# High and low weight parts side by side in a two-MLP kernel on one core

### What is the reference?

```python
qn = q / (np.linalg.norm(q, axis=1, keepdims=True) + 1e-06)      # q, k, v: 1 x 6016 x 256
kn = k / (np.linalg.norm(k, axis=1, keepdims=True) + 1e-06)
s = kn.transpose(0, 2, 1) @ qn / tau                             # 256 x 256, over the channels
a = softmax(s)
x = (v @ a).reshape(6016, 256)
h = x @ moe_w_in;   x = (h * np.cos(h)) @ moe_w_out              # 256 -> 2048 -> 256
h = x @ moe2_w_in;  y = (h * (1.0 / (1.0 + np.exp(-h)))) @ moe2_w_out
```

### Which lines change?

In all weight tiles of the MLPs the index for high and low moves from the outermost place to the innermost. A high part of 128 words, which lay in 128 neighbouring words, now lies in every second word of 256, with the low part between. Weight loads read it so, ScalarE and VectorE write it so, and the transfers of `w_scr` move the same bytes as before. `w1in_hi` and `w1in_lo` (used in `fold`, as moving operands) and the activations keep their layout.

```diff
-    w_scr = [nc.dram_tensor(f"w_scr{k}", [P, 2, 7, 2, P], F32, kind="Internal").ap() for k in range(2 * STEPS)]
+    w_scr = [nc.dram_tensor(f"w_scr{k}", [P, 7, 2, P, 2], F32, kind="Internal").ap() for k in range(2 * STEPS)]
...
-            h1w = [sb(f"h1w{s}", [P, 2, 7, 2, P], F32R, stack=first_mlp) for s in range(STEPS)]
-            w1out = [sb(f"w1out{s}", [P, 2, 4, C], F32R, stack=first_mlp) for s in (3, 2, 1, 0)][::-1]
+            h1w = [sb(f"h1w{s}", [P, 7, 2, P, 2], F32R, stack=first_mlp) for s in range(STEPS)]
+            w1out = [sb(f"w1out{s}", [P, 4, C, 2], F32R, stack=first_mlp) for s in (3, 2, 1, 0)][::-1]
...
-            w_split = sb("w_split", [P, 2, 7, 2, P], F32R, stack=first_mlp)
+            w_split = sb("w_split", [P, 7, 2, P, 2], F32R, stack=first_mlp)
...
-            kind[s] = sb(f"{'h2w' if kind is h2w else 'o2w'}{s}", [P, 2, 7, 2, P], F32R)
+            kind[s] = sb(f"{'h2w' if kind is h2w else 'o2w'}{s}", [P, 7, 2, P, 2], F32R)
...
+        def out_piece(m, low):
+            return w1out[m - PIECES][:, :, :, low].rearrange("p f c -> p (f c)")
...
-                    nc.scalar.activation(h1w[f][:, 0, to, :, :], wr[f][:, slots, :, :],
+                    nc.scalar.activation(h1w[f][:, to, :, :, 0], wr[f][:, slots, :, :],
                                          ACT.Copy).then_inc(h1w_hi_ready, 1)
...
-                    nc.scalar.activation(w_split[:, 0, :, :, :], w_form[:, 1:8, :, :],
+                    nc.scalar.activation(w_split[:, :, :, :, 0], w_form[:, 1:8, :, :],
...
-                    nc.vector.tensor_tensor(w_split[:, 1, :, :, :], w_form[:, 1:8, :, :], w_split[:, 0, :, :, :],
+                    nc.vector.tensor_tensor(w_split[:, :, :, :, 1], w_form[:, 1:8, :, :], w_split[:, :, :, :, 0],
                                             ALU.subtract).then_inc(w_form_ready, 1)
...
-                    nc.vector.tensor_tensor(h1w[f][:, 1, to, :, :], wr[f][:, slots, :, :], h1w[f][:, 0, to, :, :],
+                    nc.vector.tensor_tensor(h1w[f][:, to, :, :, 1], wr[f][:, slots, :, :], h1w[f][:, to, :, :, 0],
                                             ALU.subtract).then_inc(h1w_ready[f], 1)
...
-                        mm = three_passes(banks[:, to, j, 0:n], wt[:, 0, w - 1, j, :], wt[:, 1, w - 1, j, :],
+                        mm = three_passes(banks[:, to, j, 0:n], wt[:, w - 1, j, :, 0], wt[:, w - 1, j, :, 1],
...
-                            mm = three_passes(banks[:, x_bank(t, d), half, 0:n], w1out[s][:, 0, f, cols],
-                                              w1out[s][:, 1, f, cols], g_hi[:, slot, j, 0:n], g_lo[:, slot, j, 0:n],
+                            mm = three_passes(banks[:, x_bank(t, d), half, 0:n], w1out[s][:, f, cols, 0],
+                                              w1out[s][:, f, cols, 1], g_hi[:, slot, j, 0:n], g_lo[:, slot, j, 0:n],
...
-                            mm = three_passes(banks[:, at, half, 0:n], o2w[s][:, 0, w - 1, j, :],
-                                              o2w[s][:, 1, w - 1, j, :], g_hi[:, place, j, 0:n],
+                            mm = three_passes(banks[:, at, half, 0:n], o2w[s][:, w - 1, j, :, 0],
+                                              o2w[s][:, w - 1, j, :, 1], g_hi[:, place, j, 0:n],
```

More of the change, by code:

```diff
@@ L269, in piece @@
             part = m % PIECES
-            if m < PIECES:
-                return w[:, part % KC, part // KC * WP:(part // KC + 1) * WP]
-            return w.rearrange("p f c -> p (f c)")
+            return w[:, part % KC, part // KC * WP:(part // KC + 1) * WP]
+        def out_piece(m, low):
+            return w1out[m - PIECES][:, :, :, low].rearrange("p f c -> p (f c)")
         with nc.Block() as block:
@@ L409, in split_piece @@
                     act.wait_ge(w_landed[m % 4], 16 * (m // 4 + 1))
-                    hi = piece(w1in_hi, m) if m < PIECES else piece(w1out[m - PIECES][:, 0, :, :], m)
+                    hi = piece(w1in_hi, m) if m < PIECES else out_piece(m, 0)
                     nc.scalar.activation(hi, w_raw[:, m % 4, :], ACT.Copy).then_inc(w_hi_ready, 1)
@@ L719, in split_piece @@
                     else:
-                        hi = piece(w1out[m - PIECES][:, 0, :, :], m)
-                        lo = piece(w1out[m - PIECES][:, 1, :, :], m)
+                        hi, lo = out_piece(m, 0), out_piece(m, 1)
                     nc.vector.tensor_tensor(lo, w_raw[:, m % 4, :], hi, ALU.subtract).then_inc(w_lo_ready, 1)
```

### What does the profiler show before the change?

One profiled execution on the slowest core, in us unless ns is written; L12 is line 12 of the kernel. 1 busy time (PEld: TensorE's weight loads), 2 busy tenths in 40 slices (PEclk: granted clock), 3 DMA queues, 4 the chain that ended last, 5 costly groups with the idle time before them and its releaser, 6 DMA issues. The chain is left out here.

```text
span 1082.6 us, 21169 instructions
## 1 busy us (share of the span) xinstructions
PE 1041.7 (96%) x8718; PEld 1034.2 (96%) x8718; DVE 957.0 (88%) x1061; ACT 803.8 (74%) x871; POOL 0.8 (0%) x7
## 2 busy tenths in 40 slices
PE   7976899999999999999999899999999999999998
PEld 7965899999999999999999899999999999999998
DVE  7977898999999998999887389999999999999986
ACT  7757777787887877878766478877877877876764
POOL 0000000000000000000000000000000000000000
PEclk9988899999999999999999999999999999999999
DMA  8820001213123033033135510011011011001000
GB/s 287 299 65 1 20 1 60 81 47 127 32 97 127 15 113 127 1 127 115 57 116 195 235 45 10 31 41 40 1 40 40 2 40 40 16 25 35 21 21 15
DMA packets 18285, 76.03 MB, mean 70 GB/s; under 512 B 1808, under 2 KB 5904, under 8 KB 16144
## 3 DMA queue, kind: packets, MB, share of 16 engines
q1 hardware_dynamic: 18192, 74.72, 19.5%
HBM read 47.71 MB, written 27.00 MB: 69 GB/s over the span
## 5 line engine op out<-in xcount | busy, mean ns | idle before, releaser
L1078 PE MATMUL banks<-g_hi,w1out 128*128 128x256 f32 (+1 forms) x768 | 214.8, 280 | 0.0
L1079 PE MATMUL banks<-g_lo,w1out 128*128 128x256 f32 (+1 forms) x768 | 214.6, 279 | 0.0
L1080 PE MATMUL banks<-g_hi,w1out 128*128 128x256 f32 (+1 forms) x768 | 214.5, 279 | 0.0
L1078 PE MATMUL banks<-xf_hi,h1w 128*128 128x256 f32 (+1 forms) x672 | 191.3, 285 | 22.6 <-ACT banks L455 13.8
L1078 PE MATMUL banks<-g_hi,o2w 128*128 128x256 f32 (+1 forms) x672 | 187.3, 279 | 3.7 <-DVE g_lo L869 2.2
L1078 PE MATMUL banks<-xf_hi,h2w 128*128 128x256 f32 (+1 forms) x672 | 188.0, 280 | 2.3 <-ACT s_part L463 1.6
L1079 PE MATMUL banks<-xf_lo,h1w 128*128 128x256 f32 (+1 forms) x672 | 189.6, 282 | 0.0
L1080 PE MATMUL banks<-xf_hi,h1w 128*128 128x256 f32 (+1 forms) x672 | 189.5, 282 | 0.0
L1079 PE MATMUL banks<-xf_lo,h2w 128*128 128x256 f32 (+1 forms) x672 | 187.5, 279 | 0.0
L1080 PE MATMUL banks<-xf_hi,h2w 128*128 128x256 f32 (+1 forms) x672 | 187.5, 279 | 0.0
L1080 PE MATMUL banks<-g_hi,o2w 128*128 128x256 f32 (+1 forms) x672 | 186.9, 278 | 0.0
(11 more groups left out here) (119 smaller groups left out, 2320.0 us busy)
## 6 DMA issues: line engine op xcount, KB each, us to landing
w_scr<-w_split SPq DMA_DIRECT2D x8, 1792.0 KB, 9.3
qk_raw<-qk SPq DMA_DIRECT2D x23, 512.0 KB, 4.6
h2w<-w_scr SPq DMA_DIRECT2D x4, 1792.0 KB, 8.1
o2w<-w_scr SPq DMA_DIRECT2D x4, 1792.0 KB, 8.3
form<-v_tiles SPq DMA_DIRECT2D x11, 512.0 KB, 5.1
x_scr<-xo SPq DMA_DIRECT2D x11, 512.0 KB, 3.0
form<-x_scr SPq DMA_DIRECT2D x11, 512.0 KB, 4.1
y_tiles<-xo SPq DMA_DIRECT2D x11, 512.0 KB, 5.0
```

The costliest lines, as they stand in the source:

```text
L1078: nc.tensor.matmul(out, w_hi, m_hi, start=start, stop=False, skip_group_check=True)
L1079: nc.tensor.matmul(out, w_hi, m_lo, start=False, stop=False, skip_group_check=True)
L1080: return nc.tensor.matmul(out, w_lo, m_hi, start=False, stop=stop, skip_group_check=True)
```

### How fast was the old version?

| what | before |
|---|---|
| measured time, median | 1085.84 us |
| profiled execution: its span | 1082.6 us |
| TensorE matmuls, busy | 1041.7 us (96%), x8718 |
| TensorE weight loads, busy | 1034.2 us (96%), x8718 |
| VectorE, busy | 957.0 us (88%) |
| ScalarE, busy | 803.8 us (74%) |
| granted TensorE clock, 200 to 560 us and 640 to 1000 us | 1.00 |
| granted TensorE clock, 60 to 100 us and 100 to 200 us | 0.87 and 0.93 |

### What did the forecast say?

The prediction took TensorE as the bound, its matmuls each bringing a weight load. It summed 1085.8 us + 0 for the 8352 MLP matmuls + 1 for the splits = 1087 us, with a range of 1081 to 1105 us.

### What happened to the run time?

New time over old: 1.0264, so slower.

The changed kernel takes 1120.26 us, the median of three runs (1118.09 to 1121.79), against 1085.84 us: ratio 1.0264, 95% interval 1.0221 to 1.0307. It is slower by 34 us.

What follows compares the result with a forecast made beforehand.

Steps and rivals of the forecast that it cites:

- no change being the likeliest case: Whole kernel: a time within 1% of the kernel before, given a chance of 0.66.
- That TensorE is the bound: Where the change acts: TensorE is busy 96% of the span, and the chain of waits runs through it.
- The wider tiles hide it with 7 ns to spare: MLP matmuls of 256 columns: they start 118 ns apart, which hides a weight load of 111 ns.
- A load over every second word should still fit: plus 0: MLP weight loads: memory feeds the moving operand 256 words in 118 ns, so 8352 matmuls get no longer.
- The splits: plus 1 us: Splits of h1w on ScalarE and VectorE: strided writes a tenth longer add 1.6 us, 1 us on the path.
- The way to the slower side: MLP weight loads: stepping slows each beyond the spare 7 ns; a quarter slower, 139 ns, adds 175 us, giving 1260 us.
- Slower by over 1%: Whole kernel: a time over 1% longer than the kernel before, given a chance of 0.30.

Runs made afterwards that it cites:

- run 13: Not a label, part of "run 13 times": the kernel before, unchanged, run 13 times on the same chip as four of the experiment kernels; 1086.71 us.

### Why was the prediction wrong?

The forecast was 1087 us, no change being the likeliest case; measured were 1120.26 us. The main cause: a weight load that takes every second word is 6 to 7 ns longer (118 against 111 ns where loads set the pace, 195 against 188 ns in its record), and the TensorE stream of matmuls with 256 columns then runs at 120.0 ns from start to start instead of 115.4 on average. With such loads alone, on the old layout and with wrong weights, the kernel took 1119.59 us against 1086.71; the new layout and its writes with dense loads took 1087.96 us.

- **That TensorE is the bound** was right: it stayed so, and its busy time rose by 36 us where the time grew by 34.
- **"The wider tiles hide it with 7 ns to spare" failed.** The 118 ns came from one stretch of nine matmuls. The kernel before has two paces at 256 columns, 113 ns for 55% of that stream and 118 ns for 44%, and the first leaves 2 ns over a load's 111. A mean over the whole stream (115.4 ns) or a second stretch would have shown it. Nor is what is to spare the right measure: with only one load in three stepping, the mean load pace at 192 columns was 113.2 ns, under the quicker pace, and the 256-column stream still ran at 120 ns.
- **"A load over every second word should still fit: plus 0" failed; this is the step that decided.** It took the moving operand's 256 words in 118 ns as proof of what the weight load can read. The load has its own pace, and it depends on the step from one word taken to the next: 111 ns at step 1, 118 at step 2, 234 at step 4. The term for the 8352 matmuls was 0 and measured 7656 x 4.65 + 696 x 6.31 ns = 40 us, of which 5.6 us came back in shorter waits.
- **The splits: plus 1 us.** The forecast growth of a tenth was about right for ScalarE (954 to 1024 ns, 7%) and wrong for VectorE (1088 ns both times); on the path it came to nothing that could be measured (ratio 0.9992, 0.994 to 1.0045, with the strided writes and dense loads).
- **The way to the slower side** named the mechanism, a load slowed beyond what is hidden, and mis-sized it: a load a quarter slower, at 139 ns, and 1260 us. The load was 6% slower, and the pace 120 ns. Slower by over 1% was given 0.30, but no time between 1105 and 1260 us was worked out, and the range ended too low.

What stays open is the mechanism inside the stream: why one load longer by 7 ns adds 20 ns over the gaps behind it (with one load in six stepping, six gaps sum to 700 ns where six undisturbed ones take 680), why three in a row add no more (three gaps sum to 360 ns, whether one of the three loads steps or all), and why a dense stream has two paces. That they exist is shown; no run here tells their cause.

### What carries over to other kernels?

Keep the 128 words of a weight load side by side when each load serves one matmul of 256 columns: every second word cost 2.6% here, every fourth 90%. Where loads and matmuls are nearly in balance, get the load's own pace from a place where it is the longer of the two (here the 192-column tile), and the matmul's pace from the whole stream and not from one stretch. Do not take what one operand's read achieves as evidence for another's, and put part of the range between "hidden" and the cliff.

### What did the runs show of the hardware that was not expected?

**Two paces of the same stream.** With dense loads 256-column matmuls start 113 or 118 ns apart, at a granted clock of 1.00 (2.4 GHz) in both stretches, and stay at one for long: at 118 ns for 166 us in the kernel before and for over 400 us in the new layout with dense loads, without a gap over 130 ns. The chain of waits of the kernel before, at a change:

```profile
865.16 0.11 PE banks L1079
865.28 0.11 PE banks L1080
865.39 0.17 PE banks L1078
865.57 0.12 PE banks L1079
865.68 0.12 PE banks L1080
```

The gaps are 0.11 us, one is 0.17, and from there they are 0.12 for 165 us: the same instructions, on the same tiles, after one hesitation. In this trace all four changes with 17 us or more of an even pace on either side have a gap of 175 ns or more beside them, while other gaps as long (182 ns at 674.4 us) change nothing. The profiled spans go with the share at 113 ns: 1096.0 us at 7% (new layout, dense loads), 1082.6 us at 55% (before), 1070.4 us at 83% (one load in ninety stepping). That this is what spreads the runs of one kernel is likely and not shown, as each kernel has one trace. The kernel before, run 13 times on one chip, lay between 1076.66 and 1096.37 us; the kernels in which every load or every third took every second word, whose traces lack these two paces, lay between 1114.79 and 1121.79.

**A rare disturbance made the kernel faster.** With one load in ninety taking every second word the kernel before gave 1073.11 against 1089.3 us (ratio 0.9864). In its trace the 256-column stream has ten stretches of over 20 gaps at 118 ns between 120 and 1020 us, the surroundings of the 192-column tile of MLP 1 set aside. They are 3 to 22 us long, and all ten end two or three starts behind such a load; four more such loads in them ended nothing. The gaps in ns around the one at 669 us, with a bar where the matmul of the stepping load starts:

```
118 118 117 119 117 118 118 117 118 121 | 117 122 116 114 113 114 113 113 114 113
```

So one longer load about every 10 us ends the slower pace in this trace. It is one trace, and why a longer load does this is open.

**The cost of a step is no straight line.** 111, 118 and 234 ns for a load at steps 1, 2 and 4. The Trainium skill, TensorE: Matmul & The Clock Gate (LDWEIGHTS), puts a load at its columns over 1.2 GHz; an estimate by that page is 128 / 1.2 = 107 ns. The trace at step 1 agrees to within 4 ns; at step 2 the load is 11 ns above it and at step 4 more than twice as long, and there the measurement decides.
